# Sums of y made in the first phase, result tiles placed by kind, paced weight loads, and a last tile finished by feature units

### What is the reference?

```python
# 8 x 8 heads, 576 positions, head_dim 64; attention inside chunks of 64 positions
attn = softmax(scale * q_c @ k_c^T);  x = (attn @ v_c)      # laid out as 4608 tokens x 512
a = x @ w1;  b = x @ w2                                     # 512 -> 1024
y = ((a * b) @ w3) @ w_out                                  # 1024 -> 1024 -> 512
h = y @ w_in                                                # 512 -> 2048
g = np.maximum(h, 0.0) + alpha * np.minimum(h, 0.0)
out = g @ moe2_w_out                                        # 2048 -> 512
```

### What does the change do?

Four things are done. The sums of y (s1, s2, s3, s4 of a pair) are made by GpSimd in the first phase, in the tile y_out while it is idle, during every second tile, and stored in a new DRAM tensor y_sums; the second phase loads all seven operands ready made into five small tiles yst, two of them by ScalarE's queue, and the splits follow as fast as they are loaded. The ring of seven result tiles is replaced by places by kind: three kinds have two tiles that alternate from group to group, the fourth kind has one. The load of weight block j of the output layer waits until block j-2 has landed, and the first products of that layer wait for fewer results of the ninth tile. The ninth tile of the output layer keeps all eight of its operand chunks in SBUF and is done one output bank (128 features) after the other, so that a bank can be copied, transposed and stored while the next is computed. Tiles are moved in SBUF to make room.

```diff
-        lt = [at(f"lt{j}", o, [2, 2, TOK], F32R) for j, o in enumerate((112, 120, 152, 160, 168, 128, 136))]
-        ysrc = [at(f"ysrc{i}", 176 + 8 * i, [NY, TOK]) for i in range(2)]
-        r3x = [at(f"r3x{i}", o, [FH // 2, 2, CB], F32R) for i, o in enumerate((184, 152))]
-        c_t = [at(f"c_t{i}", o, [TOK]) for i, o in enumerate((192, 194, 196, 198, 144, 146, 148))]
+        lt = [at(f"lt{j}", o, [2, 2, TOK], F32R) for j, o in enumerate((112, 120, 152, 160, 168, 176, 184))]
+        yst = [at(f"yst{i}", o, [2, TOK]) for i, o in enumerate((192, 196, 200, 128, 132))]
+        r3x = [at(f"r3x{i}", o, [FH // 2, 2, CB], F32R) for i, o in enumerate((128, 152))]
+        c_t = [at(f"c_t{i}", 136 + 2 * i, [TOK]) for i in range(CTILES)]
         s1_g = at("s1_g", 150, [TOK])
...
-        s1_y = at("s1_y", 200, [2, TOK])
+        s1_y = at("s1_y", 204, [TOK])
...
-        lo_t = [at(f"lo_t{i}", o, [2, 2, TOK], F32R) for i, o in enumerate((160, 168, 112, 120))]
-        b16 = at("b16", 128, [FH, TOK])
-        strm = [at(f"strm{i}", o, [4, TOK]) for i, o in enumerate((176, 152))]
-        c_o = [at(f"c_o{i}", o, [2, TOK]) for i, o in enumerate((144, 148, 184, 188))]
-        o_sb = [at(f"o_sb{i}", 192 + 2 * i, [TOK]) for i in range(TS)]
+        lo_t = [at(f"lo_t{i}", o, [2, 2, TOK], F32R)
+                for i, o in enumerate((160, 168, 112, 120, 32, 40, 48, 56))]
+        b16 = at("b16", 176, [FH, TOK])
+        strm = [at(f"strm{i}", o, [4, TOK]) for i, o in enumerate((192, 152))]
+        c_o = [at(f"c_o{i}", 136 + 4 * i, [2, TOK]) for i in range(4)]
+        o_sb = [at(f"o_sb{i}", 128 + 2 * i, [TOK]) for i in range(TS)]
...
+        y_sums = nc.dram_tensor("y_sums", (TPAIRS, P, 4, 2, TOK), F32, kind="Internal").ap()
...
+        def c_tile(gi, k):
+            return k if k == 3 or gi % 2 == 0 else 4 + k
+        def c_uses(i, gi):
+            return gi if i == 3 else (gi + 1) // 2 if i < 3 else gi // 2
+        def alone_stores(i, u):
+            return c_uses(i, FH * TPAIRS) + sum(v % CTILES == i for v in range(u))
...
+        def y_slot(m):
+            return m % 3 if m < NP else m % NP % 5
+        def y_loads(m):
+            return sum(y_slot(i) == y_slot(m) for i in range(m + 1))
+        def y_source(m):
+            p, j = divmod(m, NP)
+            if p == TPAIRS:
+                return y_dram[ALONE][:, 2 * j:2 * j + 2]
+            pr = ORDER[j]
+            if pr in (1, 2):
+                return y_dram[2 * p][:, 2 * (pr - 1):2 * pr]
+            if pr == 4:
+                return y_dram[2 * p + 1][:, 2:4]
+            return y_sums[p][:, {6: 0, 3: 1, 7: 2, 5: 3}[pr]]
...
+        def fill_slot(m):
+            return m % 4 if m < PCH * TPAIRS else m - PCH * TPAIRS
...
+            def load_ysum(t, u):
+                z = t - 2 + u
+                if u == 0:
+                    sp.wait_ge(y_stored, 16 * (t + 1))
+                else:
+                    sp.wait_ge(ysum_stored, 32 * z)
+                for i in range(2):
+                    sp.dma_start(y_out[:, 2 * i:2 * i + 2, :],
+                                 y_dram[t - 2 + i].rearrange("p (h u) c -> p u h c", u=2)[:, u],
+                                 ).then_inc(ysum_loaded, 16)
+            def store_ysum(t, u):
+                z = t - 2 + u
+                sp.wait_ge(y_sum_ready, 4 * (z + 1))
+                sp.dma_start(y_sums[t // 2 - 1][:, 0:3, u], y_out[:, 0:3, :]).then_inc(ysum_stored, 16)
+                sp.dma_start(y_sums[t // 2 - 1][:, 3, u], s1_y[:, :]).then_inc(ysum_stored, 16)
+            def ysum_step(t, f):
+                if t and t % 2 == 0:
+                    if f == 0:
+                        load_ysum(t, 0)
+                    if f == 2:
+                        store_ysum(t, 0)
+                        load_ysum(t, 1)
+                    if f == 4:
+                        store_ysum(t, 1)
...
-            def load_ysrc(p):
-                if p == 0:
+                    ysum_step(t, f)
+            def load_y(m):
+                p, j = divmod(m, NP)
+                if m == 0:
                     sp.wait_ge(heads_ready, HEADS)
                     sp.wait_ge(piece_stored, 16 * 2 * WGROUPS)
-                    sp.wait_ge(y_stored, 16 * (2 * TPAIRS + 1))
-                else:
+                    sp.wait_ge(ysum_stored, 64)
+                elif j == 0 and p:
                     sp.wait_ge(l_lo_ready, NP * p)
-                for i in range(2):
-                    sp.dma_start(ysrc[i][:, :, :], y_dram[2 * p + i]).then_inc(ysrc_loaded, 16)
+                    if p < TPAIRS:
+                        sp.wait_ge(ysum_stored, 64 * (p + 1))
+                    else:
+                        sp.wait_ge(y_stored, 16 * (GROUPS + 1))
+                elif p == 0 and j >= 3:
+                    sp.wait_ge(l_lo_ready, j - 2)
+                sp.dma_start(yst[y_slot(m)][:, :, :], y_source(m)).then_inc(yst_loaded[y_slot(m)], 16)
...
+            for f in range(FA):
+                ysum_step(ALONE, f)
+                for m in (0, 1, 2) if f == 0 else (f + 1,) if 2 <= f <= 5 else ():
+                    load_y(m)
+                for b, g in ((2, 0), (4, 1), (6, 2), (7, 3), (8, 4), (8, 5), (8, 7)):
+                    if b == f + 1:
+                        sp.wait_ge(b_ready, FA * ALONE + b)
+                        load_r3(g)
...
-                    if f == 2 and p < TPAIRS - 1:
-                        load_ysrc(p + 1)
-                    if f == 2 and p == TPAIRS - 1:
-                        sp.wait_ge(l_lo_ready, NP * TPAIRS)
-                        sp.wait_ge(y_stored, 16 * (GROUPS + 1))
-                        sp.dma_start(ysrc[0][:, :, :], y_dram[ALONE]).then_inc(ysrc_loaded, 16)
-                        sp.dma_start(r3x[0][:, :, :, :].bitcast(F32),
-                                     w_in_hl[0:FH // 2, :, B12].rearrange("f p e c -> p f e c").bitcast(F32),
-                                     ).then_inc(r3x_loaded[0], 16)
+                    store_c(c_tile(gi, 1), g_dram[p, GS3][:, f])
+                    if f == 2:
+                        for m in range(NP * (p + 1), min(NP * (p + 1) + 5, YFILLS)):
+                            load_y(m)
+                        if p == TPAIRS - 1:
+                            load_r3x(0)
...
             def load_r4(j):
+                if j >= 2:
+                    sp.wait_ge(r4_loaded[j - 2], 16)
                 sp.dma_start(r4[j][:, :, :, :].bitcast(F32), w_out_hl[ORDER[j] - 1].bitcast(F32),
...
+            def sum_y(z, built):
+                a11, a12, a21, a22 = (y_out[:, i, :] for i in range(4))
+                pool.wait_ge(ysum_loaded, 32 * (z + 1))
+                pool.wait_ge(diag_built, 2 * built)
+                if z:
+                    pool.wait_ge(ysum_stored, 32 * z)
+                nc.gpsimd.tensor_tensor(s1_y[:, :], a21, a22, ALU.add).then_inc(y_sum_ready, 1)
+                pool.wait_ge(y_sum_ready, 4 * z + 1)
+                nc.gpsimd.tensor_tensor(a21, a11, a21, ALU.subtract).then_inc(y_sum_ready, 1)
+                pool.wait_ge(y_sum_ready, 4 * z + 2)
+                nc.gpsimd.tensor_tensor(a11, s1_y[:, :], a11, ALU.subtract).then_inc(y_sum_ready, 1)
+                pool.wait_ge(y_sum_ready, 4 * z + 3)
+                nc.gpsimd.tensor_tensor(a12, a12, a11, ALU.subtract).then_inc(y_sum_ready, 1)
...
-            def sum_y_s2(p):
-                pool.wait_ge(y_sum_ready, 4 * p + 2)
-                pool.wait_ge(l_lo_ready, NP * p + 1)
-                nc.gpsimd.tensor_tensor(ysrc[0][:, 0:2, :], s1_y[:, :, :], ysrc[0][:, 0:2, :],
-                                        ALU.subtract).then_inc(y_sum_ready, 1)
-            def sum_y_s4(p):
-                pool.wait_ge(y_sum_ready, 4 * p + 3)
-                pool.wait_ge(l_lo_ready, NP * p + 5)
...
+                        if pr in (1, 4, 5):
+                            pe.wait_ge(g_ready, 4 * FH * TPAIRS + {1: 10, 4: 14, 5: 16}[pr])
+                    elif pr in (1, 4, 5):
+                        pe.wait_ge(o_ready, 4 * (p - 1) + {1: 1, 4: 4, 5: 2}[pr])
...
+            def transpose_alone(n):
+                tb = BLOCKS + n
+                pe.wait_ge(o8_ready, n + 1)
+                pe.wait_ge(t_copied, tb - 1)
+                for b in range(TS):
+                    mm = nc.tensor.transpose(bank[6 + tb % 2][:, P * b:P * b + P],
+                                             c_o[3 * (n // 2)][:, n % 2, P * b:P * b + P], ident[:, :])
+                mm.then_inc(t_ready, 1)
...
+            for n in range(4):
+                if n == 2:
+                    pe.wait_ge(r4x_loaded, 16)
+                for e in range(ACH):
+                    if n == 0:
+                        pe.wait_ge(lo_hi_ready, PCH * TPAIRS + e + 1)
+                        pe.wait_ge(lo_lo_ready, PCH * TPAIRS + e + 1)
+                    for k in range(2):
+                        kk = 2 * e + k
                         if e < ACH // 2:
```

(192 more changed lines are left out.)

75 lines of the change are left out of this document (24 added, 51 removed).

### What does the profiler show before the change?

One profiled execution on the slowest core, in us unless ns is written; L12 is line 12 of the kernel. 1 busy time (PEld: TensorE's weight loads), 2 busy tenths in 40 slices (PEclk: granted clock), 3 DMA queues, 4 the chain that ended last, 5 costly groups with the idle time before them and its releaser, 6 DMA issues.

```text
span 1537.3 us, 18455 instructions
## 1 busy us (share of the span) xinstructions
PE 1469.3 (96%) x7296; PEld 1196.7 (78%) x7296; DVE 847.7 (55%) x1051; ACT 519.1 (34%) x800; POOL 330.4 (21%) x257
## 2 busy tenths in 40 slices
PE   8999999999999999999897987979998999999998
PEld 6788888888888888888675775857786888888886
DVE  5543444444444444323478787797855757575740
ACT  4433333333333333222223222232203444444431
POOL 2101112112112111000133233332202414140500
PEclk9999999999999999999998999989998999999999
DMA  6422334344343443033752442424498444444541
GB/s 233 158 69 83 130 145 151 146 156 151 137 158 130 165 151 123 21 128 119 287 185 83 150 152 96 178 89 177 167 386 323 146 163 159 155 149 162 192 144 48
DMA packets 69349, 236.09 MB, mean 154 GB/s; under 512 B 7056, under 2 KB 11152, under 8 KB 57232
## 3 DMA queue, kind: packets, MB, share of 16 engines
q1 hardware_dynamic: 62784, 216.04, 39.0%
q10 hardware_dynamic: 6480, 18.88, 3.1%
HBM read 136.32 MB, written 98.57 MB: 153 GB/s over the span
## 4 chain that ended last, share of the span: by engine, by line
PE 80%; DVE 6%; issue 4%; POOL 4%; DMA 4%; ACT 2%; ACTq 0%; DVEq 0%; SPq 0%; POOLq 0%
PE bank L580 25%; PE bank L584 24%; PE bank L581 24%; PE bank L615 2%; PE bank L594 2%; DVE neg L1157 2%; DVE c_t L1152 2%; DVE c_t L1160 2%; POOL s_g L544 2%; POOL c_t L546 2%; DMA strm<-g_dram 1%; DMA g_dram<-c_t 1%; PE bank L606 1%; PE bank L761 1%; DMA y_dram<-y_out 1%
## 5 line engine op out<-in xcount | busy, mean ns | idle before, releaser
L580 PE MATMUL bank<-lt,r 128*128 128x512 f32 x496 | 200.9, 405 | 46.8 <-ACT c_t L961 46.2
L580 PE MATMUL bank<-x,wab 128*128 128x512 f32 x576 | 230.8, 401 | 0.0
L581 PE MATMUL bank<-x,wab 128*128 128x512 f32 x576 | 224.7, 390 | 0.0
L584 PE MATMUL bank<-x,wab 128*128 128x512 f32 x576 | 224.6, 390 | 0.0
L580 PE MATMUL bank<-lo_t,r 128*128 128x512 f32 x496 | 197.9, 399 | 7.4 <-DVE lo_t L1050 7.4
L584 PE MATMUL bank<-lt,r 128*128 128x512 f32 x496 | 197.8, 399 | 0.0
L581 PE MATMUL bank<-lt,r 128*128 128x512 f32 x496 | 197.6, 398 | 0.0
L584 PE MATMUL bank<-lo_t,r 128*128 128x512 f32 x496 | 194.7, 393 | 0.0
L581 PE MATMUL bank<-lo_t,r 128*128 128x512 f32 x496 | 194.4, 392 | 0.0
L1050 DVE TENSOR_TENSOR lo_t<-strm,lo_t 128x1024 fp32r<-128x1024 f32 x72 | 135.9, 1910 | 90.5 <-ACT lo_t L1005 90.5
L961 ACT COPY c_t<-bank 128x512 f32<-128x512 f32 x128 | 74.3, 588 | 242.8 <-PE bank L584 135.1
(11 more groups left out here) (95 smaller groups left out, 2283.5 us busy)
## 6 DMA issues: line engine op xcount, KB each, us to landing
g_dram<-c_t SPq DMA_DIRECT2D x128, 256.0 KB, 2.0
strm<-g_dram SPq DMA_DIRECT2D x32, 1024.0 KB, 5.1
stage<-qkv SPq DMA_DIRECT2D x36, 768.0 KB, 4.8
w_in_hl<-piece SPq DMA_DIRECT2D x16, 1024.0 KB, 4.3
w_out_hl<-piece SPq DMA_DIRECT2D x16, 1024.0 KB, 4.2
r<-w_in_hl SPq DMA_DIRECT2D x8, 1792.0 KB, 7.8
r<-w_out_hl SPq DMA_DIRECT2D x7, 2048.0 KB, 15.6
y_dram<-y_out ACTq DMA_DIRECT2D x9, 1024.0 KB, 3.9
```

Of the source, the lines that this page charges most:

```text
L580: nc.tensor.matmul(dst, stat(HI), mov(HI), start=first, stop=False, skip_group_check=more)
L581: nc.tensor.matmul(dst, stat(LO), mov(HI), start=False, stop=False, skip_group_check=more)
L584: return nc.tensor.matmul(dst, stat(HI), mov(LO), start=False, stop=last, skip_group_check=more)
```

### What were the times without the change?

| what | value |
|---|---|
| median of 3 runs | 1541.69 us (1540.57 to 1541.96) |
| profiled execution's own time | 1539.11 us |
| its span | 1537.3 us |
| mean granted TensorE clock | 0.984 |
| PE busy | 1469.3 us (96%) |
| PEld busy | 1196.7 us (78%) |
| DVE busy | 847.7 us (55%) |
| ACT busy | 519.1 us (34%) |
| POOL busy | 330.4 us (21%) |
| DMA | 236.09 MB, mean 154 GB/s |

### What did the forecast say?

TensorE was taken to bound the first and third phases and to stall in the second on result tiles. Gains of 34 + 6 + 1 + 3.5 - 1.5 = 43 us from 1541.7 gave about 1499 us, range 1486 to 1516.

### Faster or slower?

Faster: a run takes 0.96% less time than it did.

The changed kernel takes 1526.3 us (1525.08 to 1527.49, 4 runs), the kernel before on the same chip 1541.13 us. The ratio is 0.9904, with a 95% interval of 0.9887 to 0.9921: faster by 1%, where 1499 us was forecast with 1486 to 1516 as the range. The profiled execution took 1525.72 us.

What follows compares the result with a forecast made beforehand.

Steps and rivals of the forecast that it cites:

- TensorE's waits for result tiles: Second phase: of 46.2 us in 14 waits for result tiles, 34 us were to go and 12 stay.
- the chain through GpSimd: Second phase, pair ends: GpSimd's sums of y delay sums of g, ScalarE's copies and next splits; it should vanish.
- VectorE's share: Second phase: seven extra splits at a pair's end make VectorE late by some microseconds; 12 of 46.2 us kept.
- The clock: Second phase: with fewer pauses the clock returns, roughly 1,536 matmuls at 0.225 instead of 0.237 us; could give 18, counted 6.
- The start of the third phase: The 20.45 us load waits behind weight loads; pacing leaves the same bytes ahead of it, so 1 us was counted.
- The end: After 1529.07 us: finishing by banks cuts 5.7 us to about 2, saving 3.5; chunks read faster than loaded give 1.5 back.
- The way to the other side: First phase: sums and transfers hold up GpSimd, four tiles lose over 12 us each, kernel 1548 us; slower had chance 0.03.

### Why was the prediction wrong in size and right in direction?

**Main cause.** The change makes the kernel faster by 15 us (1541.1 to 1526.3) because GpSimd's sums of y no longer stand between two pairs of tiles and most result tiles have two places instead of a ring: the second phase went from 414.07 to 394.05 us. With the ring of seven result tiles put back alone the kernel took 1533.7 us and its second phase 400.91 us, so the earlier sums are worth 13.2 us of that phase and the places by kind 6.9. It is not faster by the 42 us forecast because two new costs came in. The larger: the operand loads of the next pair, five of 512 KB, are issued in one lump ahead of the store of the one result tile that has only one place. With the same loads spread one by one over five groups the kernel took 1503.5 us, 22.8 us less. The smaller: the ninth tile's ending, one output bank after the other; with the old ending put back alone it took 1519.9 us, 6.4 us less. With both undone it took 1498.7 us. That this is the time forecast is a coincidence, as that kernel has no ending by banks, for which 2 us were counted as gain.

**TensorE's waits for result tiles: 34 of 46.2 us were to go and 12 to stay; 27.0 us stayed, with 3.0 us of waits for operands.** This step failed. The forecast followed the chain through GpSimd and counted VectorE's seven extra splits at a pair's end as the only thing left. It did not follow the store of the one result tile that has a single place through the transfer queue. In the changed kernel that store, issued at 872.09 us, took 9.63 us to land, where the median of such stores is 2.0 us, as this chain of waits shows (start us, length us, what ran):

```profile
868.91 0.38 SPq L419
869.33 0.44 SPq L419
869.82 0.43 SPq L419
870.29 0.43 SPq L419
870.77 0.74 SPq L419
871.55 0.50 SPq L431
872.09 9.63 DMA g_dram<-c_t
...
881.80 0.59 ACT c_t L1025
```

Line 419 is the five loads; line 431 is the store of another result tile, and the store that takes 9.63 us is issued right behind it. The Trainium skill, page "DMA: Bandwidth & Descriptors", section "Queues, rings and completion order", says that on each transfer engine the descriptors of one issuing engine's ring are consumed in ring order. The trace agrees: loads and stores are issued by SyncE and landed in the order of their issue, the last of the five loads at 880.41 us, the other store at 881.08 and the late one at 881.72. Spreading the loads took away all but 4.2 of the 19.7 us of these pauses, so the lump is the cause, and one place is enough without it. The 30.0 us that stayed are 19.7 us where the loads are issued, 3.7 us in the first pair at 757 us, and 6.5 us of small pauses at the ends of three pairs. The last are VectorE's share, about half of the 12 us counted for it: that it would be late was foreseen, by how much was not. A second thing was read wrongly: the forecast let the stalls at a pair's end begin with the sums of y. With these made early and the ring kept, pauses of 6.6 to 6.9 us stayed there (7.4, 7.4 and 6.2 us before), ended by a copy that waited for GpSimd's sum of g. They went only with the ring.

**The clock: 6 us were to come back, and 3.4 did.** Without its pauses of more than 0.25 us the second phase went from 368.1 us (414.07 less 46.0) to 364.7 us (394.05 less 29.4). The forecast's 18 us as the most that could come back used 0.237 us a matmul, which is 0.225 us at a clock of 0.95; its rows give 0.239 and 0.242. The long pauses that were left take the clock with them. Windows of the changed kernel around the pause at 877 us (granted clock third from the end):

```profile
876.00:882.00 6.00, 0.58 (x3) 0.15 (x1) 2.20 (x2) 0.20 (x1) 1.22 (x1) 0.91 1.02 386
882.00:888.00 6.00, 5.56 (x14) 4.40 (x15) 4.32 (x8) 0.45 (x2) 0.00 (x0) 0.52 0.18 69
888.00:894.00 6.00, 6.00 (x28) 4.94 (x27) 1.67 (x3) 2.29 (x4) 2.59 (x2) 1.00 0.35 131
```

After 5.86 us without a matmul, 14 matmuls took the time of 26: the clock of 0.52 is the lower level of 1.2 GHz for most of the window, and it is back at 2.4 GHz in the next. With the loads spread, the phase without its pauses (14.4 us) took 357.1 us, 11.0 less than before. So a pause of this kind costs its own length and some 2 us more behind it, and both terms of the sum failed by the same cause: with the loads spread the second phase is 42.5 us shorter than before (371.55 us), where the two terms together said 40. That this comes so near is in part luck: 31 us of pauses went where 34 were counted, and 11 us came back where 6 were.

**The start of the third phase: 1 us was to be won, and 1.9 were lost.** The reason given was right: pacing the weight loads leaves the same bytes ahead of the operand load. The long wait for that load was 4.60 us before and 6.52 after; without the pacing it was 6.72. What the forecast left out is that this load does not come sooner by all that the second phase gives back. The chain of waits of the changed kernel has it here, issued behind the weights:

```profile
1130.75 12.20 DMA r<-w_out_hl
...
1143.37 14.94 DMA strm<-g_dram
```

It landed at 1158.31 us, 18.6 us sooner than before (1176.91), but the second phase ended 20.8 us sooner (1133.29 after 1154.07). The wait also takes up what TensorE gains ahead of it. It was 8.1 to 8.3 us in three variants, among them the one with nothing but ScalarE's block copies moved, and 6.4 to 6.7 us in the changed kernel and two others; in the three the pause of 2.8 us between the phases was followed by no matmul at half clock, in the others by 7 or 8. With the ring of seven, where the second phase ends later (1140.29 us), the wait was 4.7 us. So a difference of 2 us in this wait alone says little about a variant.

**The end: 3.5 us were to be saved, less 1.5 for chunks that come late.** The first number was right: from the last product to the end 8.27 us became 4.74. The second was too small, and this is the other step that failed: the term was given 1.5 us and measured almost 9. The pass over one bank reads eight chunks in a quarter of the time that four banks take, but the chunks must still be loaded, two per megabyte, and split. The chain of waits of the changed kernel there:

```profile
1464.92 2.26 DVE c_o L1283 x2
1467.19 1.14 DVE lo_t L1120
...
1468.35 4.73 DMA strm<-g_alone
...
1474.05 1.04 ACT lo_t L1066
1475.09 0.49 ACT o_sb L1084
...
1475.71 1.09 PE bank L827 x4
```

The last load is issued only at 1468.35 us, when VectorE, busy with other work until 1467.19, has split a chunk out of the tile that it goes to (line 1120). TensorE stood still for 4.56 us until 1475.71. The window behind that shows the half-clock stretch:

```profile
1475.70:1481.70 6.00, 5.99 (x19) 4.96 (x19) 0.83 (x1) 1.76 (x3) 0.00 (x0) 0.50 0.37 134
```

At a clock of 0.50 these 6 us did the work of 3, so 3.0 us were lost, on 8 transposes as well as on the products. Three sets of transposes (1.3 us) moved ahead of the last product. That makes 8.9 us, against 8.66 us by which the third phase is shorter with the old ending. Moving ScalarE's block copies between its last operand copies made the kernel 1524.4 us and turned the wait into one of 4.20 us for the chunk itself, so the late chunk and not the order of ScalarE's work sets the pause.

**The way to the other side.** It was said that the sums could hold up the first phase. They did not: between 200 and 700 us TensorE was busy for 500.00 us with 36 us more of GpSimd's work, and the second phase began at 739.24 us instead of 740.00.

### What carries over to other kernels?

When an operand is prepared elsewhere and loaded ready made, ask what stands behind the new loads in the same queue: a small store whose tile has a single place turns a lump of loads into a pause of the busiest engine, and spreading the same loads over the groups takes it away. A last stage that is cut so as to finish sooner reads its operands faster; compare the rate at which they are loaded with the new rate before counting the shorter end as won. Count a pause of TensorE of several microseconds with the half-clock stretch that follows it.

### What was not expected of the hardware?

After every pause of TensorE of 3.28 us or more in the second phase and at the start of the third, though the engine had been busy before and after, 6 to 13 matmuls ran at 1.2 GHz (they started 0.427 us apart, the others 0.227), which is 1.2 to 2.6 us lost each time. Below that the length of the pause does not tell what follows. One of 3.14 us in the kernel with the ring of seven was followed by no such matmul and one of 2.37 us in the kernel before by none, but one of 2.39 us, with the loads spread and the old ending, by 7. The same pause of 2.8 us between the second and the third phase was followed by 6 to 8 of them in five of the eight kernels and by none in three.
